# The hash product of q moved from step 3 to step 0 of the even heads in a masked attention kernel

## The diff under test

In the six even slots from head 2 to head 12 the six products of `project(s, "q", 1)` are issued in step 0, after the second score and ahead of the first value product, not in step 3. VectorE takes their bits before its third reduction of maxima and not before its seventh. The first even slot with a hash (offset -2) and that of head 0 keep step 3. The projection of k stays in step 6.

```diff
--- before.py
+++ after.py
@@ -64,7 +64,7 @@
 
 MAX_AT = [2, 1, 2, 1, 1, 2, 2, 1, 0, 0, 0, 0]
 MAX_BEFORE = [sum(MAX_AT[:step]) for step in range(STEPS + 1)]
-TP_AT, HASH_AT = (0, 6), (3, 6)
+TP_AT, HASH_AT, FIRST_HASH_AT = (0, 6), (0, 6), (3, 6)
 TURN_AT = 8
 INV_AT = 9
 V_AT, X_AT = 0, 3
@@ -93,6 +93,7 @@
     has_split = property(lambda s: 0 <= s.off - 3 < HEADS)
     has_tp = property(lambda s: s.odd and -3 <= s.off < HEADS - 3)
     has_hash = property(lambda s: not s.odd and -2 <= s.off <= HEADS - 4)
+    hash_at = property(lambda s: HASH_AT if s.off > 0 else FIRST_HASH_AT)
 
 
 def all_slots(emit):
@@ -524,9 +525,9 @@
 
                     if n == MAX_BEFORE[TP_AT[0] + 3] and s.has_tp and s.off != FIRST_SLOT + 2:
                         low(s, "q", 1)
-                    if n == MAX_BEFORE[HASH_AT[0] + 1] and s.has_hash:
+                    if n == MAX_BEFORE[s.hash_at[0] + 1] and s.has_hash:
                         take_bits(s, "q", 1)
-                    if n == MAX_BEFORE[HASH_AT[1] + 1] and s.has_hash:
+                    if n == MAX_BEFORE[s.hash_at[1] + 1] and s.has_hash:
                         take_bits(s, "k", 2)
                     if s.has_max:
                         dve.wait_ge(mx_ready, s.count(STEPS, STEPS + n + 1))
@@ -725,11 +726,13 @@
                             transposes(s, x, i + 1)
                         if s.off == FIRST_SLOT + 2 and x == "q" and step == 3:
                             transposes(s, x, 1)
-                        if s.has_hash and step == HASH_AT[i]:
+                        if s.has_hash and step == s.hash_at[i] and step:
                             project(s, x, i + 1)
                     if s.has_st and step % LAG == 0:
 
                         scores(s, step + 1)
+                    if s.has_hash and step == s.hash_at[0] == 0:
+                        project(s, "q", 1)
                     if (s.off, step) in PIECE_AT:
                         piece(*PIECE_AT[s.off, step])
                     if s.has_half1 if step < LAG else s.has_half0:
```

## What the kernel has to compute

```python
def _attn_ref(q, k, v, proj):            # q, k, v: (2, 8, 768, 64), proj: (64, 6)
    q_bits = (np.einsum('bhsd,dk->bhsk', q, proj) > 0).astype(np.int64)
    k_bits = (np.einsum('bhsd,dk->bhsk', k, proj) > 0).astype(np.int64)
    powers = 2 ** np.arange(6)
    mask = np.sum(q_bits * powers, axis=-1)[:, :, :, None] == np.sum(k_bits * powers, axis=-1)[:, :, None, :]
    scores = np.where(mask, scale * np.matmul(q, k.transpose(0, 1, 3, 2)), -1000000000.0)
    attn = np.exp(scores - np.max(scores, axis=-1, keepdims=True))
    attn = attn / (np.sum(attn, axis=-1, keepdims=True) + 1e-09)
    return np.matmul(attn, v)
# then x (1536 tokens x 512): max of three products with w1, w2, w3 (to 768), times w_out (to 512);
# then x @ w_in (to 2048), ELU, @ w_out (to 512)
```

## Where the time went without the edit

| | |
|---|---|
| time, median of 3 runs | 733.82 us (732.43 to 735.16) |
| time of the profiled execution | 732.53 us, of which the span is 730.7 us |
| busy: TensorE, ScalarE, VectorE, GpSimd | 705.7, 437.7, 412.6, 383.7 us |
| mean granted TensorE clock | 0.993 |

### One profiled run, no edit

The page is one execution under the profiler, slowest core; times in us unless marked ns, Lnnn a source line. Parts: engine busy times, 40 slices in busy tenths (PEclk is TensorE's granted clock), DMA queues, the critical chain, the costliest instruction groups (busy, mean ns, idle before and its releaser), DMA issues.

```text
span 730.7 us, 10328 instructions
## 1 busy us (share of the span) xinstructions
PE 705.7 (97%) x3565; PEld 622.9 (85%) x3565; DVE 412.6 (56%) x699; ACT 437.7 (60%) x887; POOL 383.7 (53%) x345
## 2 busy tenths in 40 slices
PE   5899999999999999999999999999999999999998
PEld 4689998989989878888888888899998789999886
DVE  6768988989888874332223210556555835555510
ACT  4488989999898983133222222465666635666632
POOL 6377888888888894156647432021212642122253
PEclk9899999999999999999999999999999999999999
DMA  7656365663655010337455427056466644655253
GB/s 151 144 129 132 74 147 123 133 132 73 149 143 116 1 43 1 101 119 206 150 173 180 172 100 255 0 188 240 158 236 203 192 135 162 245 173 217 58 147 98
DMA packets 71068, 102.33 MB, mean 140 GB/s; under 512 B 29528, under 2 KB 52776, under 8 KB 71016
## 3 DMA queue, kind: packets, MB, share of 16 engines
q1 hardware_dynamic: 69160, 101.27, 47.6%
q10 hardware_dynamic: 1856, 0.40, 0.3%
HBM read 65.02 MB, written 17.83 MB: 113 GB/s over the span
## 4 chain that ended last, share of the span: by engine, by line
PE 75%; ACT 13%; issue 4%; POOL 4%; DVE 3%; DMA 1%; ACTq 0%; SPq 0%; POOLq 0%; DVEq 0%
PE banks L783 14%; PE banks L785 14%; PE banks L784 14%; PE banks L1458 6%; PE banks L1456 6%; PE banks L1457 6%; ACT probs L398 5%; ACT p_hi L399 4%; PE banks L692 2%; POOL p_lo L332 2%; PE banks L663 2%; PE banks L694 2%; PE banks L693 2%; PE banks L677 2%; PE banks L678 2%
## 5 line engine op out<-in xcount | busy, mean ns | idle before, releaser
L332 POOL TENSOR_TENSOR p_lo<-probs,p_hi 128x384 fp32r<-128x384 f32 x192 | 198.3, 1051 | 53.4 <-ACT p_hi L399 52.8
L1108 POOL TENSOR_TENSOR out_l<-out_raw,out_h 128x512 fp32r<-128x512 f32 x60 | 79.6, 1340 | 187.5 <-ACT out_h L1188 187.5
L534 DVE TENSOR_REDUCE half_max<-banks 128x1 f32<-128x384 f32 x192 | 99.7, 547 | 29.5 <-PE banks L663 28.6
L398 ACT ACTIVATE probs<-banks 128x384 f32<-128x384 f32 x192 | 95.0, 495 | 28.2 <-PE banks L678 21.9
L399 ACT ACTIVATE p_hi<-banks 128x384 fp32r<-128x384 f32 x192 | 95.1, 495 | 0.0
L783 PE MATMUL banks<-xh,wh 128*128 128x512 f32 x216 | 84.2, 390 | 0.2 <-DVE total L605 0.2
L784 PE MATMUL banks<-xl,wh 128*128 128x512 f32 x216 | 84.1, 389 | 0.0
L785 PE MATMUL banks<-xh,wl 128*128 128x512 f32 x216 | 84.1, 389 | 0.0
L783 PE MATMUL banks<-mix_hi,in_h 128*128 128x384 f32 x224 | 76.2, 340 | 0.2
L785 PE MATMUL banks<-mix_hi,in_l 128*128 128x384 f32 x224 | 75.3, 336 | 0.0
L784 PE MATMUL banks<-mix_lo,in_h 128*128 128x384 f32 x224 | 75.2, 336 | 0.0
(11 more groups left out here) (161 smaller groups left out, 1678.7 us busy)
## 6 DMA issues: line engine op xcount, KB each, us to landing
out_raw<-in_moe_w_out SPq DMA_DIRECT2D x60, 256.0 KB, 2.7
in_h<-kept_in SPq DMA_DIRECT2D x16, 896.0 KB, 4.6
in_l<-kept_in SPq DMA_DIRECT2D x16, 896.0 KB, 6.6
operands<-wh SPq DMA_DIRECT2D x36, 384.0 KB, 6.9
raw<-in_moe_w SPq DMA_DIRECT2D x18, 256.0 KB, 5.2
in_raw<-in_moe_w_in SPq DMA_DIRECT2D x16, 256.0 KB, 7.0
kept_in<-in_h SPq DMA_DIRECT2D x4, 896.0 KB, 3.7
kept_in<-in_l SPq DMA_DIRECT2D x4, 896.0 KB, 6.6
```

The costliest lines, as they stand in the source:

```text
L332: pool.tensor_tensor(p_lo[:, at, :], probs[:, step % RING, :], p_hi[:, at, :].bitcast(FP32), ALU.subtract).then_inc(pl_done, 1)
L398: act.activation(probs[:, step % RING, :], scores, ACT.Exp, scale=SCALE)
L534: dve.tensor_reduce(half_max[:, m % 2, n // 2, n % 2:n % 2 + 1], bank[:, 0:HALF], AX.X, ALU.max).then_inc(mx_read, 1)
L1108: pool.tensor_tensor(out_l[r % TILES_W][:], out_raw[r % TILES_W][:], out_h[r % TILES_W][:].bitcast(FP32), ALU.subtract).then_inc(out_lo, 1)
```

## Timing with the edit

About level: a run takes 0.43% less time than it did.

The changed kernel takes 730.24 us (median of 6 runs, 729.22 to 730.9), against 733.36 us for the kernel before (6 runs, 732.43 to 735.16). The ratio is 0.9957, with a 95% interval of 0.9945 to 0.9968: 3.1 us or 0.43% faster.

What follows compares the result with a forecast made beforehand. TensorE was taken to set the attention's pace. Filling its hole in six even slots would give 2.8 to 3.4 us, cut to 0.4 us a slot, 2.4 us, for ScalarE: 731.4 us, range 729.9 to 733.8.

Steps and rivals of the forecast that it cites:

- the hole: TensorE's stop before the first value product of six even slots; filling it gains 0.46 to 0.56 us each, 2.8 to 3.4 us.
- The one term that was mis-sized: ScalarE, nearly continuous in the odd slot, may keep some of the gain, leaving 0.4 us a slot, 2.4 us.
- The fear for the maxima products: VectorE's bits, behind its first two reductions, may delay its third to fifth and a maxima product by 0.1 to 0.2 us.
- the whole of this fear: Bits delay maxima products, ScalarE starves early and ends late; 0.6 us a slot beyond the hole's gain, 737.5 us; slower: chance 0.05.

## Looking back

### Why the prediction was right

- The time and its direction. I had forecast 731.4 us, 0.33% faster, with most of the chance within 0.5%; it is 730.24 us, 0.43% faster (ratio 0.9957, 0.9945 to 0.9968). Of the 1.2 us between the two times 0.5 us is the starting point: I counted from 733.82 us, the median of three runs, and with six it is 733.36 us. The main cause is what I had named. At the start of an even slot TensorE stood still, because the first value product overwrites a PSUM bank that ScalarE was still copying out. The last score started at 153.07 us and the value product at 153.71 us, 0.46 us after TensorE was free. In the changed kernel the six products of the hash run there and the wait is gone. With the same products three places later, behind the value products, the kernel took 734.39 us, no faster than before, and the wait was back in its trace; with only three of the six moved it took 730.16 us, as with all six.
- The size. I had counted the hole, which is TensorE's wait with or without the slow restart behind it, as 0.46 to 0.56 us in each of six even slots, 2.8 to 3.4 us. Measured are 3.1 us, with 0.55 us less a pair of heads in the traces (31.11 us before, 30.56 us after). That it comes so near to the upper figure is partly luck, for two terms that I did not have cancel each other: a slow restart of 0.08 us ahead of the old place of the hash went, and one of 0.11 us, in the value product halfway through the slot (step 6), came.
- The one term that was mis-sized was ScalarE's. I had let it keep part of the gain, 0.4 us a slot and 2.4 us in all, since it is nearly continuous in the odd slots. It kept at most the 0.11 us at step 6, where the value product now starts 0.05 us behind the end of ScalarE's copy. With one more copy of ScalarE in each of the six slots the changed kernel still took 730.44 us and a pair 30.56 us, while the old order with the same copy took 735.53 us, 2.8 us more than without it. ScalarE was close to TensorE's pace but not behind it: in the odd slot TensorE's one wait of more than 0.1 us, up to the slot of head 11, was that of about 0.3 us ahead of the value product of step 6, which was there before the change too.
- The fear for the maxima products didn't come true. I had thought that VectorE's bits, now ahead of its third reduction, could hold a maxima product up by 0.1 to 0.2 us. In the changed kernel the bits start at 154.46 us and the third reduction ends at 155.71 us, before the maxima product that needs its bank, the second of two that start from 155.83 us on. With the bits put back to their old place the kernel took 729.64 us, the same. The mechanism is real, though: with the six products behind the first three value products, 1.1 us later after the last score, the bits came later too, TensorE lost 0.21 us at that place and 0.11 us at the next maxima product, and the pair took 31.37 us. The price I gave for the whole of this fear, 737.5 us at 0.6 us a slot, should have read 733.82 + 3.6 = 737.4 us.
- Why a move of 6 x 1.05 = 6.3 us of products gave 3.1 us: no work was taken away, and a hole gives back only its own length. Of 1.05 us that left step 3 in each slot, 0.5 us came back as later value products in step 0.
- One reading in which a look at the spans alone misleads: the two profiled spans differ by 1.6 us only. Ahead of the first changed slot the two executions were 1.7 us apart already, on instructions that are the same in both. The length of a pair in the stretch with the change is the number to compare.

The Trainium skill bears on the second point: TensorE: Matmul & The Clock Gate, section Step-by-step: what each phase is for, under NX overlap, says that products in a stream hide their drain behind one another, while an isolated one pays for it. The trace agrees for the stream: products shown 0.34 us long start 0.17 to 0.18 us apart. What a wait costs the stream is read from the trace alone: the product behind the wait is followed after 0.28 us.

### What to carry to other kernels

Where the busiest engine waits for another one to empty a buffer, work that is ready and needs neither can be put right ahead of the waiting instruction. Here the gain was the length of the wait plus the restart, once each time, with six products moved as with three. A piece as long as the wait was enough, and the place mattered: three products further on, behind the waiting instruction, the gain was gone. Look next for the other holes of the same kind: moving a small product ahead of the one in the odd slots as well gave 726.6 and 726.35 us in two sets of runs, the latter 0.86% faster than the kernel before. A part of that, 0.5 us in the trace, came because VectorE's result from that product was there earlier. The longest holes are still open: in the last heads of the changed kernel, behind the last slot with a hash, the value products at 238.15, 253.21 and 261.20 us start 1.0 to 1.3 us after the last score, again behind ScalarE's copy.

### What the runs showed of the hardware that I had not expected

- With the extra copy in the old order, two copies of ScalarE from PSUM that are shown 0.49 and 0.47 us long start 0.39 us apart (155.43 and 155.82 us), so the extra copy lengthened the hole from 0.46 to 0.85 us only. Not every pair of copies is so close: the one ahead of them started 0.51 us before (154.92 us). Why the spacing differs was not tested.
- The slow restart of a product behind a short wait was in every trace: the product is shown 0.44 or 0.45 us long and the next comes 0.28 us after it, 0.10 us more than in the stream. It appears even where TensorE hardly waited: at 162.31 us in the changed kernel, 0.17 us behind the product before it. It can be smaller: with three products moved the value product at 150.76 us is shown 0.39 us long, and the next comes after 0.22 us.
- In the first 60 us executions differ by up to 3.1 us on the same instructions: 57.70, 59.37, 57.98 and 56.25 us for the same mark in four profiles (the kernel before, the changed one twice, and the one with half of the products moved), whose instructions are the same up to it. The mean granted clock of this stretch varies too: between 24 and 32 us it was 0.79 in the changed kernel, so partly at 1.2 GHz, and 1.00, 2.4 GHz throughout, in the one with half of the products moved. This window alone doesn't set the mark: with 0.79 in it the mark stood at 57.70 us in the kernel before and at 56.74 us in one with the sum of the values moved.
- The clock can cost time later too. In the profile with half of the products moved, products start 0.32 us apart from 259.08 us on, for some 3 us, behind a wait of 1.0 us for ScalarE's copy; between 260 and 265 us the mean granted clock was 0.76, so partly 1.2 GHz. The changed kernel has a wait of the same length at 261.20 us and stays at 1.00. So the spans of these two profiles can't be compared over that stretch either.
